# A two-layer feed-forward after top-k attention: the first layer's second product is formed turned, with pieces of w_out stationary

**Profile.** How to read it: one execution, slowest core, us unless ns; L and a number is a source line. 1 busy time by engine, 2 the same in 40 slices (tenths; PEclk the granted TensorE clock), 3 DMA queues, 4 the chain that set the end, 5 groups by cost and what they waited for, 6 DMA issues and landing times.

```text
span 1189.4 us, 21470 instructions
## 1 busy us (share of the span) xinstructions
PE 1139.3 (96%) x7448; PEld 909.6 (76%) x7448; DVE 843.0 (71%) x1823; ACT 702.5 (59%) x1631; POOL 499.7 (42%) x814
## 2 busy tenths in 40 slices
PE   3768999999999999999999999999999999999997
PEld 2445777777777777777877789888888888888886
DVE  7999999999999999999999992455322222222121
ACT  3888778788788788877887884444322222222221
POOL 1678555555555555555555561022222222222221
PEclk9768999999999999999999999999999999999999
DMA  5441002201022010002100003430020020010000
GB/s 166 135 140 35 10 15 76 56 14 33 15 57 69 15 32 15 25 21 56 36 13 16 24 1 125 155 111 1 1 71 1 1 71 1 1 53 1 1 36 18
DMA packets 50714, 51.19 MB, mean 43 GB/s; under 512 B 5040, under 2 KB 37808, under 8 KB 50608
## 3 DMA queue, kind: packets, MB, share of 16 engines
q1 hardware_dynamic: 50608, 49.83, 14.0%
HBM read 40.37 MB, written 9.44 MB: 42 GB/s over the span
## 4 chain that ended last, share of the span: by engine, by line
PE 90%; DVE 7%; issue 1%; POOL 1%; ACT 0%; DMA 0%; SPq 0%; POOLq 0%; DVEq 0%
PE ps L517 19%; PE ps L534 17%; PE ps L564 17%; PE ps L581 16%; PE ps L496 7%; PE ps L470 6%; PE ps L481 5%; DVE work L802 4%; DVE best L793 3%; PE ps L482 1%; PE ps L467 1%; PE ps L548 1%; POOL w_in_lo L886 0%; DMA kT_halves<-kT 0%; POOLq L157 0%
## 5 line engine op out<-in xcount | busy, mean ns | idle before, releaser
L793 DVE MAX8 best<-work 128x8 f32<-128x576 f32 x432 | 313.0, 755 | 0.1
L951 POOL TENSOR_TENSOR elu_lo<-elu_h,elu_hi 128x512 fp32r<-128x512 f32 x72 | 93.0, 1292 | 364.4 <-ACT elu_hi L619 364.4
L802 DVE MATCH_REPLACE8 work<-best,work 128x576 f32<-128x576 f32 x288 | 216.6, 752 | 0.0
L866 DVE TENSOR_SCALAR exp_h<-exp_h 128x512 f32<-128x512 f32 x72 | 30.8, 428 | 255.3 <-ACT exp_h L746 255.3
L517 PE MATMUL ps<-xT_hi,w_in_hi 128*128 128x256 f32 x576 | 175.5, 305 | 1.4 <-POOL xT_lo L892 1.4
L746 ACT ACTIVATE exp_h<-ps 128x512 f32<-128x512 f32 x72 | 43.1, 598 | 205.4 <-PE ps L564 205.4
L517 PE MATMUL ps<-xT_lo,w_in_hi 128*128 128x256 f32 x576 | 162.9, 283 | 0.0
L517 PE MATMUL ps<-xT_hi,w_in_lo 128*128 128x256 f32 x576 | 162.5, 282 | 0.0
L517 PEld LDWEIGHTS ps<-xT_hi,w_in_hi 128*128 128x128 f32 x576 | 109.1, 189 | 50.8 <-issue 46.8
L910 POOL TENSOR_SCALAR scores<-scores,bias_and_sums 128x576 f32<-128x576 f32 x144 | 108.4, 752 | 78.7 <-DVE bias_and_sums L809 78.7
L634 ACT ACTIVATE scores<-scores,bias_and_sums 128x576 f32<-128x576 f32 x144 | 112.4, 780 | 22.6 <-POOL bias_and_sums L898 21.4
(11 more groups left out here) (67 smaller groups left out, 2590.4 us busy)
## 6 DMA issues: line engine op xcount, KB each, us to landing
qT_twice<-qT SPq DMA_DIRECT2D x128, 64.0 KB, 2.3
w_in_raw<-w_in SPq DMA_DIRECT2D x8, 1024.0 KB, 5.2
w_out_raw<-w_out SPq DMA_DIRECT2D x8, 1024.0 KB, 5.5
kT_halves<-kT SPq DMA_DIRECT2D x64, 72.0 KB, 2.4
ffn_rows<-y_rows SPq DMA_DIRECT2D x18, 256.0 KB, 2.9
v_rows<-v SPq DMA_DIRECT2D x16, 256.0 KB, 2.7
rows<-ffn_rows SPq DMA_DIRECT2D x4, 1024.0 KB, 5.7
out<-out_rows SPq DMA_DIRECT2D x16, 256.0 KB, 2.5
```

Of the source, the lines that this page charges most:

```text
L793: nc.vector.max(best[:, u.t % 3, 1 + n * EIGHT:1 + (n + 1) * EIGHT], src).then_inc(done, 1)
L802: nc.vector.match_replace(wk[:, u.t % 2, :], best[:, u.t % 3, 1 + n * EIGHT:1 + (n + 1) * EIGHT], src, LOWEST).then_inc(chain if n < 2 els ...
```

**Starting point.**

| what | value |
|---|---|
| time, median of 3 runs | 1191.33 us (1191.33 to 1192.15) |
| profiled execution: its time, its span | 1191.2 us, 1189.4 us |
| TensorE busy, share of the span | 1139.3 us, 96% |
| VectorE busy | 843.0 us, 71% |
| ScalarE busy | 702.5 us, 59% |
| GpSimd busy | 499.7 us, 42% |
| chain that ended last | PE 90%, DVE 7%, issue 1%, POOL 1% |

**Reference program.**

```python
# q, k, v: 4 batches, 8 heads, 576 tokens, 64 wide
scores = scale * np.matmul(q, k.transpose(0, 1, 3, 2))
kth = np.partition(scores, -32, axis=-1)[..., -32:-31]
scores = np.where(scores >= kth, scores, -1000000000.0)
scores = scores - np.max(scores, axis=-1, keepdims=True)
attn = np.exp(scores)
attn = attn / (np.sum(attn, axis=-1, keepdims=True) + 1e-09)
x = np.matmul(attn, v)              # laid out as 2304 tokens x 512
# first layer: w_in 512 x 2048, w_out 2048 x 512
h = x @ w_in
y = (h - np.tanh(h)) @ w_out
# second layer: weights of the same shapes
h = y @ w2_in
out = np.where(h > 0.0, h, np.exp(np.minimum(h, 0.0)) - 1.0) @ w2_out
```

**Patch.**

`y_step` formed y in rows of tokens: pieces of g were stationary (128 x 128) and 512 columns of w_out moved, 6 matmuls a chunk. Now pieces of w_out are stationary and the 256 tokens of the group move, 12 matmuls a chunk; the four 128 x 256 results share the same two banks. `copy_y` reads them per tile from both banks, y is stored and loaded turned, and `rows_turn` is gone: ScalarE and VectorE split y from the loaded SBUF buffer in place of PSUM. The wait for `y_copied` of both tiles stands ahead of a group's first `y_step`, where each tile had its own.

```diff
-    scratch = nc.dram_tensor("ffn1_rows", [TILES * P, DM], F32, kind="Internal").ap()
+    scratch = nc.dram_tensor("ffn1_yT", [DM, TILES * P], F32, kind="Internal").ap()
...
+        def y_banks(j):
+            return ps[:, B_Y:B_Y + 2, :].rearrange("p b (h n) -> p (b h) n", h=2)[:, :, j * P:(j + 1) * P]
...
             def save_y(g, j):
-                sp.dma_start(scratch[tile * P:(tile + 1) * P, :].rearrange("p (c n) -> p c n", c=KC),
-                             y_rows[:, :, x_columns(tile)]).then_inc(y_saved[seq_of[tile] % RING], DMA)
+                sp.dma_start(scratch[:, tile * P:(tile + 1) * P].rearrange("(c p) n -> p c n", p=P),
+                             y_turned[:, :, x_columns(tile)]).then_inc(y_saved[seq_of[tile] % RING], DMA)
-            def load_rows(g, n):
-                sp.dma_start(rows2[:, 0:n, :], scratch[g * BANK:g * BANK + n * P, :].rearrange("(t p) n -> p t n", p=P)
+            def load_y(g, n):
+                sp.dma_start(yt_raw[:, :, 0:n * P], scratch[:, g * BANK:g * BANK + n * P].rearrange("(c p) n -> p c n", p=P)
...
-                for j in range(GN):
-                    if f == 0 and g > 0:
-                        pe.wait_ge(y_copied, (g - 1) * GN + j + 1)
-                    ts = slice(j * P, (j + 1) * P)
-                    for n, (l, r) in enumerate(((gt_hi, wout_hi), (gt_hi, wout_lo), (gt_lo, wout_hi))):
-                        mm = pe.matmul(ps[:, B_Y + j, :], l[:, i % 2, ts], r[:, f, :],
-                                       start=(f == 0 and n == 0), stop=(f == FC - 1 and n == 2))
+                if f == 0:
+                    after(pe, y_copied, g * GN)
+                for c in range(KC):
+                    cs = slice(c * P, (c + 1) * P)
+                    for n, (l, r) in enumerate(((wout_hi, gt_hi), (wout_lo, gt_hi), (wout_hi, gt_lo))):
+                        mm = pe.matmul(ps[:, B_Y + c // 2, c % 2 * N:c % 2 * N + N], l[:, f, cs], r[:, i % 2, :],
+                                       start=(f == 0 and n == 0 and c % 2 == 0), stop=(f == FC - 1 and n == 2 and c % 2 == 1))
                 mm.then_inc(y_done, 1)
-            def rows_turn(g, t):
-                pe.wait_ge(rows_in, (g + 1) * DMA)
...
-                for c in range(KC):
-                    mm = pe.transpose(turned_rows(g, t)[:, c, :], rows2[:, t, c * P:(c + 1) * P], ident[:, :])
-                mm.then_inc(rows_turned, 1)
...
             def copy_y(g, j):
-                high(y_rows[:, :, x_columns(tiles[g * GN + j])], ps[:, B_Y + j, :].rearrange("p (c n) -> p c n", c=KC)
-                     ).then_inc(y_copied, 1)
-            def rows_high(g, t):
-                sc_e.wait_ge(rows_turned, g * CPB + t + 1)
-                high(columns(yt_hi, g % 2, t), turned_rows(g, t)).then_inc(yt_high, 1)
+                high(y_turned[:, :, x_columns(tiles[g * GN + j])], y_banks(j)).then_inc(y_copied, 1)
+            def yt_high_part(g, t):
+                sc_e.wait_ge(yt_in, (g + 1) * DMA)
+                high(columns(yt_hi, g % 2, t), raw_columns(t)).then_inc(yt_high, 1)
```

More of the change, by code:

```diff
@@ L188, in build @@
         xt_end = at[0]
-        y_rows = place("y_rows", [P, KC, RING * P], offset=xt_at)
+        y_turned = place("yT_of_tiles", [P, KC, RING * P], offset=xt_at)
         g_at = at[0]
@@ L220, in build @@
         yt_lo = place("yT_lo", [P, 2, KC, BANK], F32R)
-        rows2 = place("rows", [P, CPB, DM])
+        yt_raw = place("yT_raw", [P, KC, BANK])
         res = place("out_rows", [P, CPB, DM])
@@ L229, in build @@
         REST_AT = BANK - P
-        B_ROWS = 6
         def sem(name):
@@ L256, in build @@
         w2o_high, w2o_split = sem("w2_out_high"), sem("w2_out_split")
-        rows_in, rows_turned, yt_high, yt_split = sem("rows_in"), sem("rows_turned"), sem("yt_high"), sem("yt_split")
+        yt_in, yt_high, yt_split = sem("yt_in"), sem("yt_high"), sem("yt_split")
         h2_done, exp_done, low_done, elu_done = sem("h2_done"), sem("exp_done"), sem("low_done"), sem("elu_done")
@@ L280, in columns, with raw_columns @@
             return yt[:, buf, :, t * P:(t + 1) * P]
-        def turned_rows(g, t):
-            return ps[:, t if g == 0 else B_ROWS, :].rearrange("p (c n) -> p c n", c=KC)
+        def raw_columns(t):
+            return yt_raw[:, :, t * P:(t + 1) * P]
+        def y_banks(j):
+            return ps[:, B_Y:B_Y + 2, :].rearrange("p b (h n) -> p (b h) n", h=2)[:, :, j * P:(j + 1) * P]
         W_ORDER = (("in", 0), ("out", 0), ("in", 1), ("out", 1), ("in", 2), ("out", 2), ("in", 3), ("out", 3))
@@ L315, in build @@
                 w2_out_late[4 * fb - 2 + n] = (c, c + 1)
-        ROWS_AT = {3: 0, 4: 1, 5: 2, 6: 3}
+        Y_AT = {3: 0, 4: 1, 5: 2, 6: 3}
         def at_last(s):
             return s - h_slot[LAST_GROUP]
-        ROW_STEPS = (4, 6, 8, 10)
+        Y_STEPS = (4, 6, 8, 10)
         def steps2(n):
@@ L371, in save_y @@
                 sp.wait_ge(y_copied, g * GN + j + 1)
-                sp.dma_start(scratch[tile * P:(tile + 1) * P, :].rearrange("p (c n) -> p c n", c=KC),
-                             y_rows[:, :, x_columns(tile)]).then_inc(y_saved[seq_of[tile] % RING], DMA)
-            def load_rows(g, n):
-                sp.dma_start(rows2[:, 0:n, :], scratch[g * BANK:g * BANK + n * P, :].rearrange("(t p) n -> p t n", p=P)
-                             ).then_inc(rows_in, DMA)
+                sp.dma_start(scratch[:, tile * P:(tile + 1) * P].rearrange("(c p) n -> p c n", p=P),
+                             y_turned[:, :, x_columns(tile)]).then_inc(y_saved[seq_of[tile] % RING], DMA)
+            def load_y(g, n):
+                sp.dma_start(yt_raw[:, :, 0:n * P], scratch[:, g * BANK:g * BANK + n * P].rearrange("(c p) n -> p c n", p=P)
+                             ).then_inc(yt_in, DMA)
             def load_w2_in(fb):
@@ L417, in _ @@
                         sp.wait_ge(y_saved[n], DMA)
-                    load_rows(0, CPB)
+                    load_y(0, CPB)
                 if h_in.get(s - 1, -1) >= LAST_GROUP and h_in[s - 1] % CPB == CPB - 1:
@@ L446, in _ @@
                 if g < B:
-                    sp.wait_ge(rows_turned, (g + 1) * CPB)
-                    load_rows(g + 1, CPB if g + 1 < B else TAILS)
+                    sp.wait_ge(yt_split, (g + 1) * CPB)
+                    load_y(g + 1, CPB if g + 1 < B else TAILS)
                 save(g, CPB if g < B else TAILS)
@@ L528, in y_step @@
                     wait_w1("out", f // CPB)
-                for j in range(GN):
-                    if f == 0 and g > 0:
-                        pe.wait_ge(y_copied, (g - 1) * GN + j + 1)
-                    ts = slice(j * P, (j + 1) * P)
-                    for n, (l, r) in enumerate(((gt_hi, wout_hi), (gt_hi, wout_lo), (gt_lo, wout_hi))):
-                        mm = pe.matmul(ps[:, B_Y + j, :], l[:, i % 2, ts], r[:, f, :],
-                                       start=(f == 0 and n == 0), stop=(f == FC - 1 and n == 2))
-                mm.then_inc(y_done, 1)
-            def rows_turn(g, t):
-                pe.wait_ge(rows_in, (g + 1) * DMA)
[L540 to L546, removed]
-                for c in range(KC):
-                    mm = pe.transpose(turned_rows(g, t)[:, c, :], rows2[:, t, c * P:(c + 1) * P], ident[:, :])
-                mm.then_inc(rows_turned, 1)
+                if f == 0:
[5 more added lines that the diff above has]
+                                       start=(f == 0 and n == 0 and c % 2 == 0), stop=(f == FC - 1 and n == 2 and c % 2 == 1))
+                mm.then_inc(y_done, 1)
             def h2(g, n, f):
@@ L570, in y2 @@
                 pe.wait_ge(g2_split, g * FC + f + 1)
+                if g == 0 and f == 0:
+                    pe.wait_ge(copied, T)
+                    pe.wait_ge(turned_copied, T)
+                    pe.wait_ge(x_out, EVENTS)
                 if f == 0:
@@ L600, in _ @@
                     attend(exped_u)
-                if at_last(s) in ROWS_AT:
-                    rows_turn(0, ROWS_AT[at_last(s)])
             h2(0, CPB, 1)
@@ L612, in _ @@
                         h2(g + 1, n_next, f + 2 - steps2(n))
-                    if f in ROW_STEPS and ROW_STEPS.index(f) < n_next:
-                        rows_turn(g + 1, ROW_STEPS.index(f))
         @block.scalar
@@ L728, in _ @@
                     w_high_part(n)
-                if at_last(s - 1) in ROWS_AT:
-                    rows_high(0, ROWS_AT[at_last(s - 1)])
+                if at_last(s - 1) in Y_AT:
+                    yt_high_part(0, Y_AT[at_last(s - 1)])
                 for n in w2_in_at.get(at_last(s), ()):
@@ L754, in _ @@
                         drain(g - 1, CPB)
-                    if f - 2 in ROW_STEPS and ROW_STEPS.index(f - 2) < n_next:
-                        rows_high(g + 1, ROW_STEPS.index(f - 2))
+                    if f - 2 in Y_STEPS and Y_STEPS.index(f - 2) < n_next:
+                        yt_high_part(g + 1, Y_STEPS.index(f - 2))
                     for c in w2_in_late.get(f, ()) if g == 0 else ():
```

(12 more changed lines are left out.)

**After the run.**

| | before | after |
|---|---|---|
| time, median of 17 runs | 1191.3 us | 1189.13 us |
| lowest and highest | 1191.17 to 1192.22 us | 1188.24 to 1189.44 us |
| profiled execution: time, span | 1191.2 us, 1189.4 us | 1189.04 us, 1187.2 us |

The medians lie 2.2 us apart, where a gain of 5.8 us had been forecast.

The account below looks back on a forecast made before the run. VectorE was taken as the pacer inside attention and TensorE alone after it, near 710 us. Turns, chunks behind attention and attention's costs summed to -7.9 + 0.8 + 1.3 = -5.8 us, so 1185.5 us, between 1182.5 and 1190.5 us.

Parts of the forecast that it names:

- 1.3 us for all of attention: Inside attention: extra product cost if TensorE's gaps are not slack, plus joint waits for y's copies, together put at 1.3 us.
- The 18 turns: After attention: removing all 18 calls of rows_turn saves 0.44 us a call, 7.9 us in all.
- The storing, loading and splitting of y turned: Stores and loads of y keep their size and are issued early; the split from SBUF is off the path.
- The price of a chunk: In y_step: six 512-column matmuls take 1.39 us, twelve 256-column ones 1.43 us, 0.035 us more a chunk.
- some 22 such chunks: Behind attention: some 22 of the 144 chunks pay the dearer y_step, 0.8 us in all.
- The step that failed: Inside attention: VectorE has no gap, so it is the pacer; if TensorE's 0.1 us gaps are slack, the 0.035 us vanishes.
- this case: Inside attention: TensorE's gaps are not slack, TensorE becomes the pacer, and up to 122 x 0.035 = 4.3 us are added.
- The joint wait at a group change: At each of 8 group changes: waiting for both copies of y may add up to 0.5 us, one copy.

**Why the prediction was right about the turns and wrong about attention.**

The main cause: inside attention TensorE, not VectorE, set the pace, so the dearer second product cost its full price there: 3.6 us over 114 chunks (556.82 us before the change and 560.40 us after it, from the start of h_step's chunk 6 to that of chunk 120), 3.2 us of it in the matmuls (114 x 0.028 us) and 0.4 us at the changes from one group to the next. The forecast had taken 1.3 us for all of attention. The measured time lies inside the forecast's range, 1182.5 to 1190.5 us, only because the missed cost is small beside the width of that range; the mechanism for attention was the wrong one.

- **The 18 turns.** The forecast was 0.44 us a call and 7.9 us in all, because TensorE alone sets the pace after attention. The second layer's sixteen chunks with four calls fell from 91.32 to 89.60 us, 0.43 us a call. With the old product put back and only the turns gone, the kernel took 1184.01 us against 1191.91 us, 7.9 us less. Right, in mechanism and size. The storing, loading and splitting of y turned are in that run too and cost nothing that shows, as forecast.
- **The price of a chunk.** From starts 0.232 and 0.119 us apart the forecast made 0.035 us more for twelve matmuls of 256 columns than for six of 512. The trace has 0.028 us inside attention (1.569 to 1.597 us a step). Behind attention, where the first layer's chunks follow each other with nothing between, it has twice that: the last two start 2.82 us apart before the change and 2.88 us after it, and so do most of those ahead of them. The forecast counted some 22 such chunks; 19 start after 710 us, 17 of them after the last attention matmul of TensorE. From chunk 120 to the last matmul, the kernel with the new product and the turns left in took 494.67 us against 493.61 us, so the chunks behind attention cost 1.1 us where 0.8 us had been put down: the count was too high and the price too low. The Trainium skill, TensorE: Matmul & The Clock Gate, section Wait — 56ns, not 53.3ns?, gives N / 2.4 GHz plus about 2.5 ns for back-to-back matmuls; as an estimate from that page, six of 512 and twelve of 256 columns would differ by 15 ns. The trace agrees in kind, a fixed cost for each matmul, but has about two (inside attention) to four times (behind it) the difference in a chunk, and the measurement decides.
- **The step that failed.** The forecast read "VectorE has no gap at all, so it is the pacer" from a window in which both engines were busy for all of 100 us, and allowed that small gaps of TensorE of 0.1 us were slack. With some 0.13 us a unit taken from VectorE the kernel before stayed where it was (ratio 1.0003, 0.9994 to 1.0013), VectorE got gaps, and chunks 6 to 120 took 556.81 us instead of 556.82 us. With the new product, its copies and its joint wait, but the turns left in, they took 560.40 us, as in the whole change. So TensorE had no slack and its gaps were fixed costs: the distance from the last y matmul to the next scores or product with v is 0.32 or 0.33 us in every chunk inside attention before the change, and it is the same with VectorE made lighter. VectorE's own work, 4.88 us a unit, was within 0.01 us of TensorE's 556.82 / 114 = 4.884 us, and it was full because it had a queue of more than 2 us of finished scores, left from the stage before the first layer's chunks, where VectorE does set the pace. With the change the queue ran down, and VectorE then took each unit's scores as soon as they landed. The forecast had named this case and its price, up to 4.3 us, and then took less than a third of it.
- **The joint wait at a group change.** Up to 0.5 us at each of 8 had been allowed. In six of the seven changes inside attention the first y matmul starts 0.10 us after the last transpose in place of 0.03 us, so 0.07 us each, 0.4 us in all; it is part of the 3.58 us. This reading was made from the trace alone: no run has the new product without the joint wait, so that the wait is the cause of the 0.07 us is not shown.

The sum with the measured terms: -7.8 for the turns, +3.6 for chunks 6 to 120, +0.1 before them (chunk 6 starts at 133.36 us in the changed kernel with the lighter VectorE, at 133.22 us before the change) and +1.1 behind them make -3.0 us, which is the distance of the lowest runs of each kernel (1191.17 and 1188.24 us). The medians lie only 2.2 us apart: ten of the seventeen runs of the changed kernel lie about 1 us above its lowest, and four of the seventeen of the kernel before do.

**What to carry to other kernels.**

Two engines that are both full for a whole window do not tell which one sets the pace. How long a finished operand lies before its reader takes it is worth a look, but a queue alone settles nothing either: a slower reader collects one, and a reader of the same speed can carry one along that an earlier stage left, as VectorE did here (its scores lay 3.06 us from copy to MAX8 near 150 us, and 2.82 us near 679 us). What settled it was to take a little work from one engine and to read the distances on the other: TensorE's 114 chunks stayed at 556.8 us. TensorE did not move when VectorE got lighter, and work added to TensorE cost its full price.

The Trainium skill, Perfetto Trace Analysis, section Identifying the Most-Contended Engine, says to optimize the most occupied engine first, and goes for VectorE by its busy share and for TensorE by other measures, such as the busy share of its weight loads; here VectorE stood at 100% in attention and the weight loads at 79%, and relieving VectorE by some 0.13 us a unit gained nothing.

**What the runs showed of the hardware that was not expected.**

Most runs of one kernel gather at two times about 1 us apart, and the profiles show where they part: at the first chunk of the first layer. The changed kernel's profiled execution, TensorE's clock in the windows (granted clock third from the right) and the starts of h_step's first matmuls:

```profile
104.00:106.00 2.00, 2.00 (x9) 2.00 (x10) 2.00 (x6) 1.44 (x4) 2.00 (x3) 0.50 0.34 84
```

```profile
104.35 0.41 PE L520 MATMUL ps<-xT_hi,w_in_lo 128*128 128x256 f32 x1
104.56 0.41 PE L520 MATMUL ps<-xT_lo,w_in_hi 128*128 128x256 f32 x1
```

The kernel before in its profiled execution:

```profile
104.00:106.00 2.00, 2.00 (x17) 2.00 (x17) 2.00 (x6) 1.97 (x5) 2.00 (x3) 1.00 0.37 99
```

```profile
104.21 0.28 PE L517 MATMUL ps<-xT_hi,w_in_lo 128*128 128x256 f32 x1
104.33 0.28 PE L517 MATMUL ps<-xT_lo,w_in_hi 128*128 128x256 f32 x1
```

At a granted clock of 0.50 (1.2 GHz) the starts are 0.21 us apart, at 1.00 (2.4 GHz) 0.12 us. Of the six profiles, three have this chunk at a clock of 0.50 to 0.59 (the changed kernel, and each half of the change alone), and their second chunk starts 1.0 to 1.5 us later, at 110.29 to 110.65 us; the other three have the first chunk at 1.00 and start the second at 109.17 to 109.29 us. TensorE had stood idle for 2.22, 1.75 and 1.67 us before the first chunk of the first three, and for 1.42 to 1.48 us in the others. The kernel with the lighter VectorE after the change is one of these others, and its last matmul starts 0.79 us before that of the changed kernel. The Trainium skill, TensorE: Matmul & The Clock Gate, section What's actually happening, tells of a clock that is either full or half after idle time, and that which matmuls fall into it varies from run to run; these windows agree in the two levels and in the change from one execution to the next.

What decides between the two stays open. Ten of 17 runs of the changed kernel lie at the later time and 4 of 17 of the kernel before, but in the runs of the kernel before that the experiments are compared with, 9 of 18 do (1191.88 to 1192.30 us), so the change is not shown to make it more frequent. Some runs lie 3 us and more above the lowest: 2 of those 18 (1194.40 and 1194.52 us), and 3 of 10 and 2 of 9 with VectorE made lighter, before and after the change. No trace of such a run was kept, and their cause is open.
